# Local transposes and results of one pair of heads moved ahead of the next pair's local scores

### Which function is being tuned?

```python
q_d = q.reshape(B, H, Sd, 4, D).mean(axis=3)      # k_d, v_d alike, Sd = 144
out_d = sm_attn(q_d, k_d, v_d)                    # softmax attention on the coarse sequence
out_up = np.repeat(out_d, 4, axis=2)
mask = np.abs(pos[:, None] - pos[None, :]) < 4    # local attention, 7 keys a query
scores = np.where(mask, scale * q @ k.T, -1e9)
out_local = softmax(scores) @ v
x = out_up + out_local                            # as 2304 x 512
h = x @ w_in                                      # 512 -> 1024
ln = layer_norm(h * softmax(h)) * g_ln
x = ln @ w_out                                    # 1024 -> 512
h = x @ w_in2                                     # 512 -> 2048
return (h * np.cos(h)) @ w_out2                   # 2048 -> 512
```

### Which lines change?

In TensorE's list, the two local transposes of pair 2 (`transpose_probs(2, 0)` and `(2, 2)`) now stand ahead of the group scores of pair 3, and `results(2)` stands ahead of the local scores of pair 3. No other engine's list changes, nor does any wait.

```diff
             results(1)
             transpose_probs(2, 1)
             transpose_probs(2, 3)
-            group_scores(3)
-            scores(3)
             transpose_probs(2, 0)
             transpose_probs(2, 2)
+            group_scores(3)
             results(2)
+            scores(3)
             keep_busy(3, 4)
             scores(4)
             keep_busy(4, 4)
```

### Where does the old version spend its time?

The page is one execution under the profiler, slowest core; times in us unless marked ns, Lnnn a source line. Parts: engine busy times, 40 slices in busy tenths (PEclk is TensorE's granted clock), DMA queues, the critical chain, the costliest instruction groups (busy, mean ns, idle before and its releaser), DMA issues.

```text
span 683.4 us, 12796 instructions
## 1 busy us (share of the span) xinstructions
PE 673.7 (99%) x4767; PEld 598.9 (88%) x4767; DVE 438.3 (64%) x836; ACT 405.2 (59%) x857; POOL 204.9 (30%) x301
## 2 busy tenths in 40 slices
PE   7899999999999999999999999999999999999998
PEld 4678889889889899999899988999889998899986
DVE  6788887665662233358787879966665676555563
ACT  4668976555564756466566666654544766444544
POOL 5898854554523555402122231400000000000000
PEclk9999999999999999999999999999999999999999
DMA  8973422222000000536434445443222336322202
GB/s 278 276 226 129 140 91 78 77 76 77 26 1 1 1 1 1 185 139 226 176 138 166 179 155 211 129 179 109 108 108 107 119 128 242 142 110 107 108 2 92
DMA packets 20286, 82.78 MB, mean 121 GB/s; under 512 B 1920, under 2 KB 8064, under 8 KB 17152
## 3 DMA queue, kind: packets, MB, share of 16 engines
q1 hardware_dynamic: 20224, 81.96, 34.6%
HBM read 62.56 MB, written 19.40 MB: 120 GB/s over the span
## 4 chain that ended last, share of the span: by engine, by line
PE 96%; DVE 3%; issue 1%; ACT 1%; POOL 0%; ACTq 0%; POOLq 0%; DVEq 0%
PE ps L1683 29%; PE ps L1660 26%; PE ps L1546 15%; PE ps L1508 15%; PE ps L1528 2%; PE ps L1480 2%; PE ps L1430 1%; PE ps L1415 1%; PE ps L1466 1%; PE ps L1440 1%; PE ps L1455 1%; PE ps L1555 1%; DVE soft L1124 0%; PE ps L1444 0%; DVE xT L1175 0%
## 5 line engine op out<-in xcount | busy, mean ns | idle before, releaser
L1660 PE MATMUL ps<-y_parts,w_parts 128*128 128x384 f32 x1008 | 184.7, 336 | 0.0
L1660 PEld LDWEIGHTS ps<-y_parts,w_parts 128*128 128x128 f32 x1008 | 177.2, 188 | 3.8 <-ACT part L973 0.2
L1683 PE MATMUL ps<-wo,g_hi 128*128 128x512 f32 x576 | 178.2, 390 | 0.0
L1683 PEld LDWEIGHTS ps<-wo,g_hi 128*128 128x128 f32 x576 | 107.5, 188 | 20.6
L1683 PE MATMUL ps<-wo,g_lo 128*128 128x512 f32 x288 | 113.0, 392 | 0.0
L1318 DVE TENSOR_TENSOR h<-ps,part 128x384 f32<-128x384 f32 x72 | 40.0, 555 | 99.7 <-PE ps L1660 99.5
L1546 PE MATMUL ps<-ln_hi,w_split 128*128 128x384 f32 x384 | 103.3, 339 | 0.0
L973 ACT ACTIVATE part<-ps 128x384 f32<-128x384 f32 x72 | 35.2, 489 | 70.8 <-PE ps L1660 70.8
L1508 PE MATMUL ps<-w_split,x_hi 128*128 128x512 f32 x288 | 72.8, 395 | 0.7 <-DVE xT L1179 0.5
L1546 PEld LDWEIGHTS ps<-ln_hi,w_split 128*128 128x128 f32 x384 | 69.8, 188 | 0.0
L1546 PE MATMUL ps<-ln_lo,w_split 128*128 128x384 f32 x192 | 64.3, 335 | 0.0
(11 more groups left out here) (116 smaller groups left out, 956.8 us busy)
## 6 DMA issues: line engine op xcount, KB each, us to landing
w_parts<-w_kept SPq DMA_DIRECT2D x16, 1792.0 KB, 7.3
w_kept<-w_parts SPq DMA_DIRECT2D x8, 1792.0 KB, 6.7
qk_in<-in_qk SPq DMA_DIRECT2D x16, 586.0 KB, 3.9
vblk<-in_v_blocks SPq DMA_DIRECT2D x16, 384.0 KB, 5.7
v<-in_v_rows SPq DMA_DIRECT2D x16, 288.0 KB
result<-o_sb SPq DMA_DIRECT2D x18, 256.0 KB, 6.0
xT<-in_w_in SPq DMA_DIRECT2D x8, 512.0 KB, 7.8
raw_wo<-in_w_out SPq DMA_DIRECT2D x8, 512.0 KB, 8.6
```

The source lines that it names most:

```text
L1660: last = nc.tensor.matmul(product_ps(s, k), w[:, m, a, c, :], y_parts[:, n, b, c, :], start=(not adds and c == 0 and m == 0 and n == 0), s ...
L1683: last = nc.tensor.matmul(o_ps(tile), g[n][:, t * P:(t + 1) * P], wo[:, p, w, f, :], start=(first and m == 0), stop=(done and m == 2))
```

### What were the times without the change?

| | before |
|---|---|
| median of 3 runs | 683.17 us |
| profiled execution's own time | 683.4 us (its span) |
| TensorE busy | 673.7 us, 99% |
| VectorE busy | 438.3 us, 64% |
| ScalarE busy | 405.2 us, 59% |
| GpSimd busy | 204.9 us, 30% |
| chain that ended last | TensorE 96%, VectorE 3%, issue 1%, ScalarE 1% |

### Faster or slower?

The edit hardly moved the run time (+0.17%).

| | before | after |
|---|---|---|
| median of 20 runs each, taken in turns | 683.52 us | 684.83 us |
| lowest to highest | 682.79 to 686.55 | 684.24 to 685.45 |
| ratio | | 1.0017, 95% interval 1.0011 to 1.0024 |
| profiled execution, its span | 683.4 us | 683.1 us |
| profiled execution, mean granted clock | 0.997 | 1.000 |

The kernel became 0.17% slower, about 1.2 us (0.8 to 1.6). The two profiled executions say the opposite, 683.4 us before and 683.1 us after. An execution's timed value is 1.8 us above its span (the profiled one after: 684.87 and 683.1), so a usual execution of before has a span near 681.7 us. The first profile of before is thus of an unusual execution, which bears on much of what follows.

What follows compares the result with a forecast made beforehand. The front's chain of waits, mostly on VectorE, was taken to bound the start of the first hidden layer. Scores 2.2 us later, less 1.28 us idle, left about 0.8: 683.17 + 0.75 = 683.9 us, range 682.8 to 685.1.

Steps and rivals of the forecast that it cites:

- The front sets the cost, and a shift of the first hidden layer passes to the end.: Until the first hidden layer starts at 39.20 us, VectorE carries most waits; its shift passes on nearly whole, TensorE being full.
- The early group output does not help, since the sum of pair 2 stands behind the shift of pair 3.: On VectorE: group results copied about 2 us earlier, but the unchanged order keeps pair 3's shift ahead of pair 2's sum.
- The scores end 2.2 us later, the idle 1.28 us takes most of it, 0.8 us is left.: Pair 3's scores end near 30.2 instead of 28.0; VectorE's sum of pair 2 starts about 31.9 instead of 31.05.
- The stretch at half clock falls on transposes and group scores instead.: On TensorE from 24.66 us: granted clock 0.50 costs the transposes about what the scores get back.
- If the clock stays full, the scores end near 29.4 and the change is nil.: Alternative case: clock full from 24.5 us on, pair 3's scores end near 29.4, no change in time; no chance given.
- Faster, because the low stretch vanishes.: Rival: transposes fill TensorE's gap, VectorE and ScalarE come forward 0.5 us, 682.7 us; faster by over 0.2% given 0.04.
- TensorE idles 1.5 us before the scores of pair 4, and the clock falls again.: Worse end: after that idling, results of pair 3 come 1 us later still, 685 us; slower beyond 0.2% given 0.12.

### Why was the prediction right in direction and range, and where its sum was off?

Measured: 683.52 us before, 684.83 us after, ratio 1.0017 (1.0011 to 1.0024). Predicted was +0.75 us, to 683.9 us, "within 0.2%", range to 685.1 us. The measured loss is about 1.2 us (0.8 to 1.6).

**The main cause** is that the change puts transposes and results of pair 2 ahead of the local scores of pair 3, and those scores head the longer chain: VectorE's shift, the exponential, the probabilities, and by VectorE's fixed order the sum of pair 2 as well. Take as a fixed mark VectorE's reduction that opens the local probabilities of pair 2, ahead of all that the change touches. In executions with the clock at full all along, the first hidden layer starts 15.52 us after the mark in the kernel before and 16.95 us in the kernel after, 1.43 us later, and from there to the end every profiled execution but one took 644.2 to 644.5 us. With only the local scores moved behind the results the kernel took 685.45 us, 1.7 us over before; with only the transposes moved ahead 683.21 us, no loss; with the results cut in two and the scores between them 683.93 us, and about 70% of the longer front gone.

Point by point:

- *The front sets the cost, and a shift of the first hidden layer passes to the end.* Right. Ten kernels had fronts between 14.53 and 17.60 us, and their times run with them, from 0.93 us under to 1.68 us over before, within the 0.6 us by which the kernel before differs from itself.
- *The early group output does not help, since the sum of pair 2 stands behind the shift of pair 3.* Right but not complete. With the sum put ahead of the shift on VectorE the kernel still took 684.21 us, 0.84 us over before: the probabilities of pair 3 then waited 0.52 us for their exponential. The scores are needed for themselves, not only as the thing ahead in a queue.
- *The scores end 2.2 us later, the idle 1.28 us takes most of it, 0.8 us is left.* This is the term that was mis-sized. Between executions at full clock the shift of pair 3 starts 2.8 us later (4.47 and 7.27 us after the mark), the idle time of 1.22 us is used up, and the sum of pair 2 is 1.51 us later. What was missed is a wait: ahead of the results TensorE now waits 0.55 us for GpSimd's sums of the values, which the old order hid behind the scores. 2.2 + 0.55 = 2.75 us, against the 2.8 us measured, and the forecast shift with it is 0.75 + 0.55 = 1.3 us, against 684.83 - 683.52 = 1.31 us between the medians. No run took that wait away alone; the sum is what speaks for it.
- *The stretch at half clock falls on transposes and group scores instead.* Wrong: the clock was at 1.00 there. The reading for the old order came from an execution with TensorE at half clock for about 3.4 us, which had pushed its scores back by 1.3 us, and the dip was taken as part of the kernel. Counted on both sides, it cancelled in the difference, which is luck. It also covered the missed wait: at half clock the group scores would have ended only after the sums of the values (27.46 against 26.57 us in the kernel with only the transposes moved, which had the dip), so that no wait would have been left.
- *If the clock stays full, the scores end near 29.4 and the change is nil.* The first half came true: allowing for the earlier start of that execution by 0.48 us they ended at 29.5. But nil only against that one execution, whose front was 16.90 us long. Most executions of before have no such dip. Half clock for 3.4 of 683 us lowers the mean clock by about 0.0025, and of 87 timed runs of it beside the experiments only five had a mean clock of 0.997 or 0.998, with times of 685.3 to 686.3 us, where the medians were 683.4 to 683.8.
- *Faster, because the low stretch vanishes.* It vanished from the profile, not from the kernel's usual run, where it had not been.
- *TensorE idles 1.5 us before the scores of pair 4, and the clock falls again.* The gap came, 1.63 us, but the clock stayed at 1.00. With six more filler matmuls in it the kernel took 684.88 us, no better.

The measured 684.83 us lies 0.9 us above the forecast of 683.9 us. Of that, 0.56 us is the larger shift (1.31 and not 0.75 us), which the missed wait accounts for, and 0.35 us is the kernel before itself, whose median was 683.17 us in three runs and 683.52 us in twenty. The range was wide enough for both.

What stays open: in one execution of before GpSimd waited 1.81 us for the load of q and k of pair 6 and TensorE then 0.78 us, which gives back over half of the lead of the shorter front. Whether this makes the upper lot of before's runs was not settled: with a later load of other weights no span exceeded 682.1 us, but the median stayed (683.22 against 683.37 us). Nor is it known what lowers the mean clock to 0.999 in 8 of the 20 timed runs of after, whose median is 685.11 us against 684.42 us for the other 12; runs of before with 0.999 are not longer throughout, so how much of the loss this makes stays open.

### What carries over to other kernels?

In the list of an engine that works in a fixed order, put first the work that heads the longest chain on the other engines; results that are consumed late can wait. Before summing durations, look at the granted clock of the stretch and at how the profiled execution stands to the median of the timed ones: if it is over a microsecond slow, its waits and its slack are those of an exception. When moving work forward, check each of its inputs for how long it has been ready, since the old order may have hidden a producer that is only just in time.

### What did the runs show of the hardware that was not expected?

- The clock falls to half in some executions and not in others of the same instructions: 0.50 between 24.6 and 26.1 us in the first profile of before, 1.00 in the second, with the same idle gaps of TensorE of 0.66 and 0.49 us. The dip lengthened the front by 1.38 us. The kernel with only the transposes moved ahead had the dip too, with gaps of 0.65 and 0.31 us. What decides it is open. The Trainium skill, "TensorE: Matmul & The Clock Gate", section "Why this matters for your kernels", warns of idle gaps between bursts of matmuls, but of gaps several times longer than these. By that the clock should have stayed full; it fell, though in the 12 us ahead of it no gap of TensorE was longer than 0.66 us.
- A gap of 1.63 us on TensorE in the kernel after left the clock at 1.00.
- GpSimd's addition of 72x256 elements took 0.72 us in nine traces and 1.57 us in the three where VectorE began a subtraction of weights 0.30 to 0.32 us into it. The subtraction took 0.68 us in those three: it was the addition that lost time, though it had begun first.
